# First attention set split by rounding transfers and from PSUM, in a fused attention and two-layer feed-forward kernel

### Which function is being tuned?

```python
# q, k, v: (4, 8, 576, 64); f: (4, 8, 576)
scores = scale * q @ k^T
decay  = cum[..., :, None] - cum[..., None, :]        # cum = cumsum(log(clip(f, 1e-4, 1)))
attn   = softmax(where(causal, -1e9, scores + decay))
x      = (attn @ v) as 2304 tokens x 512
h = x @ w_in;  g = max(h, 0) + alpha * min(h, 0);  x = g @ w_out          # first layer, 512 -> 2048 -> 512
h = x @ w_in2; g = 0 if h <= -1, h if h >= 1, else (h + 1)^2 / 4          # second layer
y = g @ w_out2
```

### Which lines change?

The first set (passes 0 to 7) no longer uses the buffers `qk_raw`, `hi`, `lo`, `v_raw` and `v_st`. Its q, k and v go in grouped transfers into the places of weight chunks 8 to 15 (`HOME` = 8), which are loaded later: SyncE brings the raw values, and GpSimd issues transfers that round on the way and write the `hi` parts. GpSimd still subtracts. ScalarE's roundings of q, k, v and of the first weight chunks in set 0 go; ScalarE takes over the division by the sum from GpSimd, and rounds the output from PSUM into `x_hi`, after which VectorE subtracts from PSUM into `x_lo` (before: a copy by VectorE, a rounding by ScalarE, a subtraction by GpSimd). Four weight chunks instead of eight are split in set 0, two of them by GpSimd, and the other twelve during block 1; all their roundings are transfers. The times of set 0's steps are new; those of the other sets stay.

```diff
+HOME = FC - H
+QK_GROUPS = [(0, 2), (2, 5), (5, H)]
+V_GROUPS = [(0, 3), (3, H)]
-W1_FIRST = 8
+W1_FIRST = 4
 def low_by_pool(c):
-    return c % 2 == 1 and c >= FC
+    return c % 2 == 1 and c >= FC or c < W1_FIRST and c % 2 == 0
 WHEN = [
     {
-        "load_qk": [-3.654], "load_cum": [-2.811], "load_v": [-1.379], "high": [-2.198], "low": [-2.53],
-        "score": [-1.667, -1.528], "reduce": [-1.426, -1.18], "exp": [-1.047, -0.868], "v_high": [0.37],
-        "v_low": [0.136], "rden": [-0.923], "norm": [-0.637], "turn": [0.02], "evacuate": [0.359], "pt_low": [0.34],
-        "value": [0.674], "join": [0.839],
+        "low": [-2.5], "score": [-1.9, -1.85], "reduce": [-1.8, -1.65], "exp": [-1.6, -1.4], "rden": [-1.1],
+        "norm": [-0.95], "turn": [-0.7], "evacuate": [-0.15], "pt_low": [0.07], "v_low": [-0.9], "value": [0.3],
+        "fetch": [0.5], "join": [0.7],
     },
...
+        def qk_home(n):
+            return w_hi[:, HOME + n, :]
+        def v_home(n):
+            return w_lo[:, HOME + n, 0:2 * SPLIT_X // P * D]
...
+            def load_qk_first(g):
+                n0, n1 = QK_GROUPS[g]
+                sp.dma_start(first_raw[0:D, HOME + n0:HOME + n1, 2 * SPLIT_X:4 * SPLIT_X],
+                             qk[n0:n1, 0:D, 0:2 * SPLIT_X].rearrange("h p s -> p h s")).then_inc(s_qk0[g], 16)
+            def rows_first(n):
+                sp.dma_start(qk_home(n)[D:D + 2, 3 * SPLIT_X:4 * SPLIT_X].bitcast(F32),
+                             cum_parts[n:n + 1, :, 0:SPLIT_X].bitcast(F32)).then_inc(s_cum0[group_of(QK_GROUPS, n)], 16)
...
 def first_units(step):
-                            pe.wait_ge(s_xlo[step[2]], 1)
+                            pe.wait_ge(s_join, 2 * X_PARTS[step[2]][1])
...
+                if kind == "norm" and n < H:          # ScalarE
+                    act.wait_ge(s_rden, n + 1)
+                    for at, off in zip(shape.tiles, shape.off):
+                        t = prob[:, buf, off:off + KEYS[at]]
+                        last = nc.scalar.activation(t, t, ACT.Copy, scale=rden[:, buf, at:at + 1])
+                    last.then_inc(s_norm, 1)
                 if kind == "fetch":
                     act.wait_ge(s_pv, groups(n + 1))
+                    if n < H:
+                        rows = slice(D * (n % 2), D * (n % 2) + D)
+                        nc.scalar.activation(x_hi[rows, n % H // 2, 0:qw], ps_o[0:D, buf, 0:qw], ACT.Copy).then_inc(s_ocopy, 1)
+                        return
...
                     if n < H:                         # VectorE, join
-                        dve.wait_ge(s_pv, groups(n + 1))
-                        nc.vector.tensor_copy(x_raw[D * (h % 2):D * (h % 2) + D, h // 2, 0:qw],
-                                              ps_o[0:D, buf, 0:qw]).then_inc(s_join, 1)
+                        dve.wait_ge(s_ocopy, n + 1)
+                        rows = slice(D * (h % 2), D * (h % 2) + D)
+                        nc.vector.tensor_tensor(x_lo[rows, h // 2, 0:qw], ps_o[0:D, buf, 0:qw],
+                                                x_hi[rows, h // 2, 0:qw].bitcast(F32), ALU.subtract).then_inc(s_join, 1)
...
+                if kind == "low" and n < H:           # GpSimd
+                    pool.wait_ge(s_qk0[group_of(QK_GROUPS, n)], 16)
+                    pool.wait_ge(s_qk0_cast[group_of(QK_GROUPS, n)], 32)
+                    t = qk_home(n)
+                    nc.gpsimd.tensor_tensor(t[0:D, 2 * SPLIT_X:4 * SPLIT_X], first_raw[0:D, HOME + n, 2 * SPLIT_X:4 * SPLIT_X],
+                                            t[0:D, 0:2 * SPLIT_X].bitcast(F32), ALU.subtract).then_inc(s_qklo, 1)
...
+            def qk_high_first(g):
+                n0, n1 = QK_GROUPS[g]
+                nc.gpsimd.dma_start(w_hi[0:D, HOME + n0:HOME + n1, 0:2 * SPLIT_X],
+                                    qk[n0:n1, 0:D, 0:2 * SPLIT_X].rearrange("h p s -> p h s")).then_inc(s_qk0_cast[g], 16)
+                nc.gpsimd.dma_start(w_hi[D:2 * D, HOME + n0:HOME + n1, SPLIT_X:3 * SPLIT_X],
+                                    qk[n0:n1, D:2 * D, 0:2 * SPLIT_X].rearrange("h p s -> p h s")).then_inc(s_qk0_cast[g], 16)
...
             def load_high(c):
+                if c >= W_SEMS:
+                    w_low_wait(pool, c - W_SEMS)
+                if c >= HOME:
+                    pool.wait_ge(s_score, tiles(c - HOME + 1))
                 nc.gpsimd.dma_start(w_hi[:, c, :], w1[c, :, :]).then_inc(s_w_cast[c % W_SEMS], 16)
```

More of the change, by code:

```diff
@@ L227 @@
 ]
-LOADS = ("load_qk", "load_cum", "load_v")
 KINDS = set().union(*WHEN)
@@ L275, in layer1_steps @@
     for n in range(NPASS):
-        steps += [(time, step) for time, step in pass_steps(n)
-                  if n > 1 or step[0] not in LOADS or (n == 1 and step[0] == "load_v")]
+        steps += pass_steps(n)
     for T in range(1, NBLK):
@@ L291, in layer1_steps @@
             steps.append((end + Y_STORE, ("store_y", T)))
-    for part, (high, low) in enumerate(X_FIRST):
-        steps += [(high, ("x_high", 1, part)), (low, ("x_low", 1, part))]
     for c in range(FC):
@@ L298, in layer1_steps @@
             time, lag = W1_LATER + (c - W1_FIRST) * W1_LATER_EVERY, W1_LATER_LAG
-        steps += [(time + lag, ("w_low", c))]
-        steps += [(time, ("w_high", c))] if c < W1_FIRST else [(time - W1_HIGH_AHEAD, ("load_high", c))]
+        steps += [(time + lag, ("w_low", c)), (time - W1_HIGH_AHEAD, ("load_high", c))]
         steps += [(time - W1_AHEAD, ("load_w1", c))] if c > 0 else []
@@ L318, in sem @@
             return ctx.enter_context(nc.semaphore(name))
+        with ExitStack() as early:
+            first_raw = sb("first_raw", [P, FC, 2 * DM], scope=early)
         w_hi = sb("w_hi", [P, FC, 2 * DM], F32R)
@@ L328, in attention_feed_forward @@
         half_col = sb("half_col", [P, 1])
+        warm = sb("warm", [P, len(X_PARTS)])
         with ExitStack() as late:
@@ L382, in attention_feed_forward @@
         s_ident0, s_ident = sem("ident_cleared"), sem("ident_ready")
+        s_qk0, s_qk0_cast, s_cum0 = [[sem(f"{name}{g}") for g in range(len(QK_GROUPS))]
+                                     for name in ("qk_first", "qk_hi_first", "cum_first")]
+        s_v0, s_v0_cast = [[sem(f"{name}{g}") for g in range(len(V_GROUPS))] for name in ("v_first", "v_hi_first")]
+        s_const = sem("const_rows_set")
         s_qk_in, s_cum_in = [[sem(f"{name}{buf}") for buf in range(2)] for name in ("qk_in", "cum_in")]
@@ L439, in units_back, with group_of @@
             return 1 if isinstance(T, int) and T <= NBLK + (u < 4) else 3
+        def group_of(parts, n):
+            return next(g for g, (n0, n1) in enumerate(parts) if n0 <= n < n1)
+        def qk_home(n):
+            return w_hi[:, HOME + n, :]
+        def v_home(n):
+            return w_lo[:, HOME + n, 0:2 * SPLIT_X // P * D]
         def w_low_wait(eng, c):
@@ L449, in load_qk @@
             def load_qk(n):
-                ge(sp, s_qklo, n - 1)
-                ge(sp, s_qhi, n - 1)
+                if n >= H + 2:
+                    sp.wait_ge(s_qklo, n - 1)
+                    sp.wait_ge(s_qhi, n - 1 - H)
                 shape, row = shape_of(n), n // (2 * H) * H + n % H
@@ L458, in load_v @@
             def load_v(n):
-                ge(sp, s_vlo, n)
+                if n > H:
+                    sp.wait_ge(s_vlo, n)
                 kt, row = (shape_of(n).kw + P - 1) // P, n // (2 * H) * H + n % H
@@ L463, in load_cum @@
             def load_cum(n):
-                ge(sp, s_score, tiles(n - 1) if n > 0 else 0)
+                if n == H:
+                    sp.wait_ge(s_cum_st, 16)
+                if n >= H + 2:
+                    sp.wait_ge(s_score, tiles(n - 1))
                 kw, row = shape_of(n).kw, n // (2 * H) * H + n % H
@@ L517, in load_w1 @@
                     w_low_wait(sp, c - W_SEMS)
+                if c >= HOME:
+                    sp.wait_ge(s_pv, groups(c - HOME + 1))
                 sp.dma_start(w_raw[:, c, :], w1[c, :, :]).then_inc(s_w[c % W_SEMS], 16)
@@ L523, in load_w2, with load_v_first @@
                 if c >= W_SEMS:
-                    sp.wait_ge(s_whi, W1_FIRST + c - W_SEMS + 1)
+                    sp.wait_ge(s_whi, c - W_SEMS + 1)
                 sp.dma_start(w_raw[:, c, :], w2[c, :, :]).then_inc(s_w[c % W_SEMS], 16)
+            def load_qk_first(g):
+                n0, n1 = QK_GROUPS[g]
+                sp.dma_start(first_raw[0:D, HOME + n0:HOME + n1, 2 * SPLIT_X:4 * SPLIT_X],
+                             qk[n0:n1, 0:D, 0:2 * SPLIT_X].rearrange("h p s -> p h s")).then_inc(s_qk0[g], 16)
+            def load_v_first(g):
+                n0, n1 = V_GROUPS[g]
+                kt = SPLIT_X // P
+                sp.dma_start(w_raw[:, HOME + n0:HOME + n1, kt * D:2 * kt * D],
+                             v[n0:n1, :, 0:kt, :].rearrange("h p k d -> p h (k d)")).then_inc(s_v0[g], 16)
+            def rows_first(n):
+                sp.dma_start(qk_home(n)[D:D + 2, 3 * SPLIT_X:4 * SPLIT_X].bitcast(F32),
```

(131 more changed lines are left out.)

10 lines of the change are left out of this document (3 added, 7 removed).

### What does the profiler show before the change?

One profiled execution on the slowest core, in us unless ns is written; L12 is line 12 of the kernel. 1 busy time (PEld: TensorE's weight loads), 2 busy tenths in 40 slices (PEclk: granted clock), 3 DMA queues, 4 the chain that ended last, 5 costly groups with the idle time before them and its releaser, 6 DMA issues.

```text
span 1031.8 us, 17526 instructions
## 1 busy us (share of the span) xinstructions
PE 996.2 (97%) x6249; PEld 914.2 (89%) x6249; DVE 572.4 (55%) x1461; ACT 477.7 (46%) x1103; POOL 558.7 (54%) x548
## 2 busy tenths in 40 slices
PE   3679999999999999999999999999999999999998
PEld 2578999999999999999999998888888888888898
DVE  6698855655665566566656356552533525243345
ACT  6756765655665665666654242431312304132222
POOL 5778866677776777776775445632414214231322
PEclk9999999999999999999999999999999999999999
DMA  5683242232332332232421244011001101100010
GB/s 175 219 304 90 61 115 70 60 113 72 86 98 70 99 96 66 78 99 62 118 73 37 72 164 186 0 41 42 1 1 41 41 0 41 41 0 0 20 42 21
DMA packets 42683, 77.74 MB, mean 75 GB/s; under 512 B 4528, under 2 KB 25072, under 8 KB 42608
## 3 DMA queue, kind: packets, MB, share of 16 engines
q1 hardware_dynamic: 41456, 72.57, 22.7%
q0 software_dynamic: 1152, 4.19, 1.3%
HBM read 62.97 MB, written 13.78 MB: 74 GB/s over the span
## 4 chain that ended last, share of the span: by engine, by line
PE 91%; DVE 5%; issue 2%; ACT 1%; DMA 1%; POOL 1%; DVEq 0%
PE ps_u L668 29%; PE ps_u L654 28%; PE ps_s L668 10%; PE ps_s L654 10%; PE ps_t L609 4%; PE ps_s L594 3%; PE ps_o L634 2%; PE ps_s L596 2%; PE ps_o L630 2%; DVE w_lo L931 1%; PE ps_o L623 1%; DVE rden L858 1%; DVE pt L864 1%; DVE g_tmp L887 0%; DMA w_raw<-w 0%
## 5 line engine op out<-in xcount | busy, mean ns | idle before, releaser
L1022 POOL TENSOR_TENSOR g_lo<-g_tmp,g_hi 128x288 fp32r<-128x288 f32 (+3 forms) x208 | 199.4, 965 | 342.6 <-ACT g_hi L772 342.1
L668 PE MATMUL ps_u<-g_hi,w_hi 128*128 128x288 f32 (+3 forms) x672 | 214.4, 319 | 0.5 <-DVE y_sum L914 0.5
L654 PE MATMUL ps_u<-x_hi,w_hi 128*128 128x288 f32 (+3 forms) x664 | 212.4, 320 | 0.1
L668 PE MATMUL ps_u<-g_lo,w_hi 128*128 128x288 f32 (+3 forms) x672 | 211.4, 315 | 0.0
L668 PE MATMUL ps_u<-g_hi,w_lo 128*128 128x288 f32 (+3 forms) x672 | 210.7, 314 | 0.0
L654 PE MATMUL ps_u<-x_lo,w_hi 128*128 128x288 f32 (+3 forms) x664 | 209.3, 315 | 0.0
L654 PE MATMUL ps_u<-x_hi,w_lo 128*128 128x288 f32 (+3 forms) x664 | 208.8, 314 | 0.0
L777 ACT ACTIVATE g_tmp<-g_tmp,half_col 128x512 f32<-128x512 f32 (+1 forms) x80 | 54.5, 682 | 283.7 <-DVE g_tmp L898 283.7
L1005 POOL TENSOR_TENSOR prob<-prob,rden 128x576 f32<-128x576 f32 (+4 forms) x160 | 126.9, 819 | 73.2 <-DVE rden L860 73.2
L668 PEld LDWEIGHTS ps_u<-g_hi,w_hi 128*128 128x128 f32 x672 | 127.2, 189 | 7.5 <-DVE y_sum L914 0.7
L668 PEld LDWEIGHTS ps_u<-g_lo,w_hi 128*128 128x128 f32 x672 | 127.4, 190 | 6.0
(11 more groups left out here) (86 smaller groups left out, 1786.1 us busy)
## 6 DMA issues: line engine op xcount, KB each, us to landing
qk_raw<-qk SPq DMA_DIRECT2D x48, 384.0 KB, 3.4
w_raw<-w SPq DMA_DIRECT2D x32, 512.0 KB, 5.5
v_raw<-v SPq DMA_DIRECT2D x32, 160.0 KB, 2.5
w_hi<-w POOLq DMA_DIRECT2D x8, 512.0 KB, 5.3
y<-y_sum SPq DMA_DIRECT2D x4, 1024.0 KB, 4.5
qk_raw<-qk SPq DMA_DIRECT2D x8, 448.0 KB, 4.0
y_scratch<-y_sum SPq DMA_DIRECT2D x6, 576.0 KB, 3.9
x_raw<-y_scratch SPq DMA_DIRECT2D x4, 768.0 KB, 4.5
```

The lines of the kernel that those rows point to most:

```text
L654: last = nc.tensor.matmul(unit_bank(T, u), w[:, fc, P * k:P * k + P], x[:, k, 0:n], start=(k == 0 and x is xh and w is w_hi), stop=(k == K ...
L668: last = nc.tensor.matmul(unit_bank(T, u), w[:, fc, DM + P * m:DM + P * m + P], x[:, c, 0:n], start=(c == 0 and w is w_hi and x is gh), st ...
L1022: nc.gpsimd.tensor_tensor(gl[:, fc % HALF, 0:w], gt[:, fc % RING, 0:w], gh[:, fc % HALF, 0:w].bitcast(F32), ALU.subtract).then_inc(s_glo, 1)
```

### How long did it take before?

| | before |
|---|---|
| median of 3 runs | 1033.84 us (1033.32 to 1037.76) |
| profiled execution, own time | 1033.95 us |
| its span in the trace | 1031.8 us |
| TensorE busy | 996.2 us (97%) |
| VectorE busy | 572.4 us (55%) |
| GpSimd busy | 558.7 us (54%) |
| ScalarE busy | 477.7 us (46%) |

### Did it help?

The kernel now needs 2.4% more time.

| | before | after |
|---|---|---|
| median | 1033.58 us (1032.22 to 1037.76) | 1058.72 us (1057.12 to 1061.05) |
| ratio to before | | 1.0242, 95% interval 1.022 to 1.0265 |
| profiled execution, own time / span in the trace | 1033.95 / 1031.8 us | 1057.12 / 1055.3 us |
| TensorE busy | 996.2 us | 997.6 us |
| block 1 starts (first matmul into `ps_u` in the chain) | 48.65 us | 66.15 us |

A forecast was written before the change was run, and what follows sets the result against it. TensorE is nearly full from 90 us, so only earlier idle time counts; in set 0 ScalarE leads, though not full. About 4.5 plus 4 us gained, 2 given back: about 6.5 us saved, 1027 us, range 1018 to 1035.

The forecast's parts named there:

- TensorE's later work is unchanged, and only the idle time of the first 90 us is at stake: From 90 us on TensorE is busy 938.06 of 942.00 us; winnable before: 9.2, 3.0 and 4.8 us idle.
- A period of 3.3 us a pass: In set 0, products with v follow every 3.3 us instead of 3.94, saving about 4.5 us over seven periods.
- About 4 us more: Between set 0 and block 1, the output no longer passes through three engines, saving about 4 us.
- Block 1 starts 8 to 9 us earlier: At the end of set 0, the shorter period and output path together start block 1 8 to 9 us earlier.
- The sum: Over the whole kernel, the gains less the part given back: about 6.5 us saved, 1027 us.
- 2 us given back in block 1: Between 60 and 90 us, four more weight subtractions, 5.4 us, move to VectorE; with room ahead and behind, 2 us lost.
- The strongest way to the other side: Weight chunks 4 to 15 late throughout block 1: some 12 us lost against 8 gained, near 1038 us; no separate chance given.

### Why was the prediction wrong?

Forecast were 1027 us and a range of 1018 to 1035; measured were 1058.72.

- *TensorE's later work is unchanged, and only the idle time of the first 90 us is at stake.* Nearly right: it is busy 996.2 us before and 997.6 after, and the added idle time lies in the first 150 us.
- *A period of 3.3 us a pass, since ScalarE leads and both it and VectorE lose work.* Right as a size: the last products with v are 3.25 us apart in the mean. The reason is half borne out. ScalarE, busy 22.74 of 28 us before, has no step in the chain between the products at 36.14 and 40.08; VectorE takes all of it but the product itself, with a weight subtraction of 1.13 us among its steps, and no such subtraction stands in the chain of the last five steps after. But the kernel before with only four weight chunks split in set 0, which takes four roundings and four subtractions away, started block 1 at 48.92 us against 48.65: its passes waited for loaded q and k instead. In the changed kernel all of q, k and v had landed by 33.6 us, ahead of the last five steps, so the two reasons are not separated.
- *About 4 us more, since the output no longer passes through three engines.* This term was far too large: before, block 1 starts 1.22 us after the last product with v begins (47.43 and 48.65), and in the changed kernel 1.20 us after it. Of that path only GpSimd's subtraction of the output, 1.77 us, stands in the chain before.
- *Block 1 starts 8 to 9 us earlier.* This step failed: it starts 17.5 us later. The sum priced only engines, and took for granted that the transfers that replaced the engines' work would be there in time. **The main cause:** GpSimd, which both issues the rounding transfers and subtracts, stood 13.66 us at the issue of one of them, until those ahead of it had landed; the subtractions of the following passes stood behind it, and the first product with v came 14.3 us later than before. The other 3.2 of the 17.5 us are two stretched operations of VectorE behind it (4.95 and 3.40 us), less what the shorter period gave back. Moving this one issue behind the subtraction of pass 4 removed the hold and brought 8.4 us (1050.34); with the raw loads of three weight chunks held back as well, 15.0 us (1043.7), with no transfer or operation taken away. The weight loads alone are not it: held back without moving the issue, they left the hold at 11.88 us and the time at 1056.03.
- *What made the hold long* are the rounding transfers of q and k into 64 partitions: leaving 0.75 MB of them out cut that hold to 3.82 us, with a new one of 4.57 at the next issue, and brought the subtraction of pass 2 forward by 7.5 us, whereas 1.5 MB of weight loads held back brought 1.3 us. In the opening 384 KB into 64 partitions took 8.1 us plain and 9.9 us rounding, against 3.3 us into 128 later on. The Trainium skill, "SBUF — State Buffer", section "Door 1: The DMA port swizzle", says that partitions 0 to 63 reach only 8 of the 16 ports and gives 196 against 328 GB/s for transfers of 1 MiB. This trace agrees in direction, but crowding, rounding and port are not separated here.
- *2 us given back in block 1, since VectorE has room.* Mis-sized: 6.0 us. In the second 50 us of block 1 the room was not where it was needed: four more weight subtractions stand on the chain there (3.65, 1.15, 1.56 and 1.13 us), and TensorE's idle time in it grew from 0.66 to 4.35 us. In the kernel before, this part of the change alone cost 6.1 us (1039.46), of which its trace shows 4.2 as more idle time of TensorE in that stretch.
- *The strongest way to the other side* saw late weight chunks in block 1, near 1038 us. The sign was right, the place wrong: VectorE never idled for a weight chunk there, and the transfers hurt in the opening instead.

Still open: the first score starts 6.5 us later than before in the changed kernel, behind the transfer of the decay rows, and is at 13.49 us or later in every variant of it. Putting these rows ahead of the large transfers was not tried. With the issue moved and the weight loads held back, block 1 still starts 4.5 us late; taking the rounding transfers of heads 2 to 7 away by half then brought the start 2.0 us forward (51.17) and changed the time by no more than the runs scatter (1043.47).

### What carries over to other kernels?

Work that moves from an engine to a transfer needs a price of its own: when it lands, what is queued with it, and into how many partitions it goes. An engine that issues transfers between its own computations can be held by an issue, as GpSimd was, so put the issues that are needed late behind the computations that are needed early. And before counting on a shorter period from relieved engines, read from the chain whose steps stand between two passes, and relieve one engine by itself: ScalarE was the busiest here, with 22.74 of 28 us, and had no step there.

### What did the hardware show?

- A transfer issued by GpSimd can hold GpSimd with no semaphore in the program: 13.66 us here, shown in the trace as idle time that ended by "issue". The hold ended when an earlier transfer of GpSimd's had just landed: at 29.71 us after a landing at 29.3, at 28.46 after 28.05 with the weight loads held back, and at 23.14 after 22.8 with half the rounding transfers left out. It does not go by bytes: with the issue of v moved, a weight chunk of 512 KB in rows of 4 KB was issued at the same place after 0.18 us, where v, 320 KB in pieces of 512 bytes, had stood for 13.66. What GpSimd lacked is argued, not shown.
- VectorE operations were stretched while GpSimd worked back to back: a two-column operation that mostly takes 0.17 us took 4.93 us in the changed kernel (from 36.08, with GpSimd busy 9.97 of the 10 us from 30 to 40), 6.27 us in the run with one issue moved, and 2.91 us with the weight loads held back as well. It went both ways: beside the weight subtraction that took VectorE 3.49 us (from 43.29), a subtraction of GpSimd's that mostly takes 1.27 us took 2.24 (from 45.65). That GpSimd is the reason was not tested by itself. The Trainium skill, "SBUF — State Buffer", section "SBUF: two separate sides", says that VectorE and GpSimd share a port pair as an exclusive lock, which some VectorE operations take and which is held for a whole instruction. These rows fit in kind, but the wait outlasted several GpSimd instructions.
